# Attention and two MLPs on one core: the first MLP's Strassen products moved from its second matrix product to its first, over token tiles 1 and 2 together, with GpSimd splitting the second MLP's w_out blocks

### What does this kernel compute?

```
def _attn_ref(q, k, v):                     # B, H, S, D = 2, 8, 768, 64
    gamma = 1.0 - 2.0 ** (-5.0 - np.arange(H))
    for t in range(S):
        state = gamma[None, :, None, None] * state + np.einsum('bhd,bhe->bhde', k[:, :, t], v[:, :, t])
        y[:, :, t] = scale * np.einsum('bhd,bhde->bhe', q[:, :, t], state)

def _moe_ref(x, w_in, w_out, alpha):        # x: 1536 x 512, w_in: 512 x 2048, w_out: 2048 x 512
    h = x @ w_in
    g = np.maximum(h, 0.0) + alpha * np.minimum(h, 0.0)
    return g @ w_out

def _moe2_ref(x, w_in, w_out, a, b):
    h = x @ w_in
    P = a[0] + a[1]*h + a[2]*h*h + a[3]*h*h*h
    Q = 1.0 + np.abs(b[0]) * np.abs(h) + np.abs(b[1]) * h*h
    return (P / (Q + 1e-06)) @ w_out

def reference(**kwargs):
    x = attention output as 1536 rows (tokens) of 512
    return _moe2_ref(_moe_ref(x, ...), ...)
```

### What was edited?

Tile 0 stays plain, but with its own split w_out blocks that now stay in `w_out`. Tiles 1 and 2 are taken together in 8 iterations. In each, the first product for two hidden blocks and both tiles is a Strassen product: 7 products of 6 matmuls of 512 columns, from combinations of the tokens (`xc`, made beside tile 0) and of w_in (`w_sums`, `wc_hi`, `wc_lo`, made an iteration ahead). ScalarE copies four of the products out of PSUM, VectorE adds the others, both rectify, tile 1's second product (2 x 12 matmuls) follows one iteration behind, and tile 2's activations go to HBM (`kept_g`). A stage of 16 plain second products (12 matmuls each) for tile 2 follows, with the activations loaded again and split, beside the split of the second MLP's w_in. Its w_out blocks are split in the iterations, through one buffer `w2_parts` (high half by ScalarE, low half by GpSimd), and stored to HBM; all 16 are loaded again later. In the attention, only the units of tile 0 are split at once.

```diff
+            def keep_late(s):
+                sp.wait_ge(late_split, s + 1)
+                sp.dma_start(kept_w2[s], w2_parts[:, :, :].rearrange("p a c -> p (a c)").bitcast(F32)
+                             ).then_inc(late_kept, 16)
+            def keep_g2(i, row):
+                sp.wait_ge(g1_made, 4 * i + 3 + row)
+                sp.dma_start(kept_g[2 * i + row], h1(i, row, 2)).then_inc(g2_kept[2 * (i % 2) + row], 16)
...
+            def load_w2(s):
+                if s < 2:
+                    sp.wait_ge(wc_lo_ready, 4 * NP)
+                else:
+                    sp.wait_ge(w2_done, s - 1)
+                sp.dma_start(staged[:, 2 + s % 2, :].rearrange("p (k n) -> p k n", k=KC),
+                             w2_in[:, s * P:(s + 1) * P].rearrange("(k p) n -> p k n", p=P)
+                             ).then_inc(w2_loaded[s % 2], 16)
...
+            def late_hi_part(s):
+                act.wait_ge(late_raw[s % 2], 16 * (s // 2) + 16)
+                if s > 0:
+                    act.wait_ge(late_kept, 16 * s)
+                nc.scalar.activation(w2_parts[:, 0, :], staged[:, s % 2, :], ACT.Copy).then_inc(late_hi, 1)
...
+            for m in range(KC):
+                x2_hi(0, m)
+            for i in range(NP):
+                copy_product(i, 0)
+                if i > 0:
+                    rectify(i - 1, 3)
+                copy_product(i, 1)
+                rectify(i, 0)
+                copy_product(i, 2)
+                if i + 1 < NP:
+                    wc_hi(i + 1)
+                g1_hi(2 * i)
+                late_hi_part(2 * i)
+                rectify(i, 1)
+                copy_product(i, 3)
+                rectify(i, 2)
+                g1_hi(2 * i + 1)
+                late_hi_part(2 * i + 1)
+            rectify(NP - 1, 3)
+            for f in range(NF - 1):
+                g2_hi(f)
+                if f == 1:
+                    for m in range(KC):
+                        x2_hi(1, m)
+                w2_hi_part(f)
...
+            for i in range(NP):                      # VectorE
+                add(i, 1)
+                if i > 0:
+                    leaky(i - 1, 3)
+                add(i, 2)
+                if i + 1 < NP:
+                    w_sums(i + 1)
+                add(i, 3)
+                leaky(i, 0)
+                g1_lo(2 * i)
+                add(i, 4)
+                leaky(i, 1)
+                add(i, 5)
+                leaky(i, 2)
+                g1_lo(2 * i + 1)
+                add(i, 6)
...
+            def late_lo_part(s):                     # GpSimd
+                pool.wait_ge(late_hi, s + 1)
+                pool.tensor_tensor(w2_parts[:, 1, :], staged[:, s % 2, :], w2_parts[:, 0, :].bitcast(F32),
+                                   ALU.subtract).then_inc(late_split, 1)
+            wc_lo(0)
+            for i in range(NP):
+                if i + 1 < NP:
+                    wc_lo(i + 1)
+                late_lo_part(2 * i)
+                late_lo_part(2 * i + 1)
...
+            def product(i, m):                       # TensorE; 6 matmuls of 512 columns
+                w, slot, ready, sums, copies = ((4, 0, 1, 1, 2), (3, 1, 2, 3, 0), (1, 2, 3, 5, 0), (6, 0, 4, 0, 5),
+                                                (2, 3, 4, 6, 0), (0, 4, 4, 0, 7), (5, 4, 4, 0, 8))[m]
+                if i > 0 and sums:
+                    pe.wait_ge(added, 6 * (i - 1) + sums)
+                if copies and 4 * (i - 1) + copies > 0:
+                    pe.wait_ge(copied, 4 * (i - 1) + copies)
+                pe.wait_ge(wc_lo_ready, 4 * i + ready)
...
+            for i in range(NP):
+                for m in (M1, M2, M4, M7):
+                    product(i, m)
+                if i > 0:
+                    tile1_second(2 * i - 2)
+                product(i, M5)
+                product(i, M3)
+                if i > 0:
+                    tile1_second(2 * i - 1)
+                product(i, M6)
+            tile1_second(NF - 2)
+            tile1_second(NF - 1)
+            for f in range(NF - 3):
+                tile2_second(f)
+            pe.wait_ge(x2_lo_ready, 2 * KC)
+            pe.wait_ge(w2_done, 1)
+            l2_first(0, 0)
+            tile2_second(NF - 3)
...
```

More of the change, by code:

```diff
@@ L87, in build @@
             mask = ab("mask", [P, P])
+        w_out = sb("w_out", [P, NF, 2, HB], F32R)
         with ExitStack() as over:
@@ L90, in ob @@
                 return over.enter_context(nc.sbuf_tensor(name, shape, dt))
[L92 to L99, removed]
+            wc_even = ob("wc_even", [P, 7, 2, HT])
+            wc_odd = ob("wc_odd", [P, 5, 2, HT])
+            xc = ob("xc", [P, 5, 2, 2, TT])
         with ExitStack() as over:
[L101 to L104, removed]
+            wc_even_sum = ob("wc_even_sum", [P, 7, 2, HT], F32)
+            wc_odd_sum = ob("wc_odd_sum", [P, 5, 2, HT], F32)
+            xc_sum = ob("xc_sum", [P, 5, 2, 2, TT], F32)
         w_in = sb("w_in", [P, NF, 2, HB], F32R)
+        with ExitStack() as over:
+            x_top = ob("x_top", [P, KC, NTOK], F32)
         x_hi = sb("x_hi", [P, KC, NTOK], F32R)
@@ L110, in build @@
         staged = sb("staged", [P, 4, HB])
[L111 to L115, removed]
         g_hi = sb("g_hi", [P, 2, TT], F32R)
         g_lo = sb("g_lo", [P, 2, TT], F32R)
+        with ExitStack() as over:
+            below = ob("below", [P, 2, TT], F32)
+            w2_parts = ob("w2_parts", [P, 2, HB])
+            wc_odd_end = ob("wc_odd_end", [P, 2, 2, HT])
+        with ExitStack() as over:
+            ob("below_too", [P, 2, TT], F32)
+            ob("w2_parts_too", [P, 2, HB])
+            wc_odd_end_sum = ob("wc_odd_end_sum", [P, 2, 2, HT], F32)
         hsq = sb("hsq", [P, TT])
@@ L138, in build @@
         acc_ps = banks[:4]
-        h_ps = (banks[7], banks[6])
+        out_ps = banks[4:]
         g0_ps = (banks[4], banks[5])
[L141 to L145, removed]
+        h_ps = (banks[3], banks[2])
+        babs, den = banks[0], banks[1]
+        M1, M2, M4, M7, M5, M3, M6 = range(7)
+        SUMS = ((4, 5), (2, 4), (0, 2), (5, 7))
         table_ps = banks[7]
@@ L153, in token_half, with out_slot, in_slot, combos @@
             return slice(half * TT // 2, (half + 1) * TT // 2)
[L155 to L161, removed]
+        def out_slot(f):
+            return (f + NF - 5) % NF
+        def in_slot(f):
+            return (f + 2) % RING
         def l1_bank(n):
[L164 to L179, removed]
+            return banks[1 if n == 1 else 6 if n % 2 else 7]
+        def combos(i, first, last, part, sums=False):
+            even, odd, end = (wc_even_sum, wc_odd_sum, wc_odd_end_sum) if sums else (wc_even, wc_odd, wc_odd_end)
+            if i % 2 == 0:
+                return even[:, first:last, part, :]
+            if first >= 5:
+                return end[:, first - 5:last - 5, part, :]
+            return odd[:, first:last, part, :]
+        def m_bank(i, slot):
+            return banks[4 + (5 * i + slot) % 4][:, :]
+        def h1(i, row, tile):
+            src = (x_sum, x_top)[i % 2]
+            return src[:, 2 + row, T1] if tile == 1 else src[:, row, T2]
+        def g2_buffer(f):
+            return (x_sum, x_top)[f // 2 % 2][:, 2 + f % 2, T2]
+        raw_in = staged[:, 2:4, :].rearrange("p s (h c) -> p (s h) c", c=HT)
+        def token_half(half):
+            return slice(half * TT // 2, (half + 1) * TT // 2)
         consts_loaded = sem("consts_loaded")
@@ L189, in build @@
         v_loaded = [sem(f"v_loaded{i}") for i in range(3)]
-        wo_loaded = sem("wo_loaded")
-        wc_stored = sem("wc_stored")
-        wc_loaded = [sem(f"wc_loaded{i}") for i in range(2)]
+        x_kept = sem("x_kept")
+        in_loaded = [sem(f"in_loaded{i}") for i in range(2)]
+        in_hi = sem("in_hi")
+        in_done = sem("in_done")
+        wo_loaded = [sem(f"wo_loaded{i}") for i in range(2)]
+        wo_hi_ready = sem("wo_hi_ready")
+        wo_done = sem("wo_done")
+        raw_loaded = sem("raw_loaded")
+        wsum_made = sem("wsum_made")
+        wc_hi_ready = sem("wc_hi_ready")
+        wc_lo_ready = sem("wc_lo_ready")
+        xsum_made = sem("xsum_made")
+        xc_hi_ready = sem("xc_hi_ready")
+        xc_lo_ready = sem("xc_lo_ready")
+        late_raw = [sem(f"late_raw{i}") for i in range(2)]
+        late_hi = sem("late_hi")
+        late_split = sem("late_split")
+        late_kept = sem("late_kept")
+        late_loaded = [sem(f"late_loaded{i}") for i in range(4)]
+        w2_loaded = [sem(f"w2_loaded{i}") for i in range(2)]
+        w2_hi = sem("w2_hi")
+        w2_done = sem("w2_done")
+        h1_done = sem("h1_done")
+        h1_read = sem("h1_read")
+        below_made = sem("below_made")
         g0_hi_ready = sem("g0_hi_ready")
@@ new lines, in load_wo, with load_raw @@
+            def load_wo(f):
+                if f > 1:
+                    sp.wait_ge(wo_done, f - 1)
```

(166 more changed lines are left out.)

691 lines of the change are left out of this document (260 added, 431 removed).

### What does the profiler show before the change?

The page is one execution under the profiler, slowest core; times in us unless marked ns, Lnnn a source line. Parts: engine busy times, 40 slices in busy tenths (PEclk is TensorE's granted clock), DMA queues, the critical chain, the costliest instruction groups (busy, mean ns, idle before and its releaser), DMA issues.

```text
span 579.9 us, 9301 instructions
## 1 busy us (share of the span) xinstructions
PE 571.6 (99%) x3415; PEld 487.2 (84%) x3415; DVE 365.5 (63%) x561; ACT 361.6 (62%) x644; POOL 263.8 (46%) x220
## 2 busy tenths in 40 slices
PE   8999999999999999999999999999999999999997
PEld 7888788888899889999999888888888888888886
DVE  5777876663667576876676776655655545555544
ACT  3544424423555455565556888888787877787874
POOL 0045987853000000000001678787676776676773
PEclk9999999999999999999999999999999999999999
DMA  9998558765899988566572920000100000200002
GB/s 189 224 234 177 214 222 273 277 242 217 324 310 327 332 302 301 199 235 239 192 264 61 377 86 1 1 1 0 73 0 1 1 0 0 73 1 2 0 1 72
DMA packets 70696, 87.59 MB, mean 151 GB/s; under 512 B 42112, under 2 KB 58752, under 8 KB 67584
## 3 DMA queue, kind: packets, MB, share of 16 engines
q1 hardware_dynamic: 58032, 83.92, 43.6%
q10 hardware_dynamic: 12624, 3.15, 3.1%
HBM read 62.42 MB, written 24.64 MB: 150 GB/s over the span
## 4 chain that ended last, share of the span: by engine, by line
PE 95%; DMA 2%; DVE 1%; ACT 1%; issue 0%; POOL 0%; POOLq 0%
PE bank L1239 22%; PE bank L1125 15%; PE bank L1126 15%; PE bank L1127 15%; PE bank L1171 14%; PE bank L1148 8%; DMA raw_k<-in_k 2%; PE bank L1072 2%; PE bank L1112 1%; PE bank L1061 1%; PE bank L1179 1%; PE bank L1084 1%; PE bank L1258 1%; PE bank L1104 1%; DVE probs L682 0%; ACT qT L428 0%
## 5 line engine op out<-in xcount | busy, mean ns | idle before, releaser
L1023 POOL TENSOR_TENSOR upper<-upper,hsq 128x512 f32<-128x512 f32 x48 | 62.2, 1296 | 216.5 <-ACT upper L609 216.5
L1125 PE MATMUL bank<-x_hi,w_in 128*128 128x512 f32 (+1 forms) x384 | 150.4, 392 | 1.0 <-DVE bank L835 1.0
L1126 PE MATMUL bank<-x_lo,w_in 128*128 128x512 f32 (+1 forms) x384 | 149.8, 390 | 0.0
L1127 PE MATMUL bank<-x_hi,w_in 128*128 128x512 f32 (+1 forms) x384 | 149.4, 389 | 0.0
L1239 PE MATMUL bank<-w_out,g_hi 128*128 128x512 f32 x376 | 115.8, 389 | 0.0
L889 DVE SCALAR_TENSOR_TENSOR bank<-bank,guess 128x512 f32<-128x512 f32 (+1 forms) x48 | 33.0, 688 | 96.5 <-ACT guess L629 96.5
L1125 PEld LDWEIGHTS bank<-x_hi,w_in 128*128 128x128 f32 x384 | 72.2, 188 | 16.3 <-DVE bank L835 1.4
L1127 PEld LDWEIGHTS bank<-x_hi,w_in 128*128 128x128 f32 x384 | 72.1, 188 | 15.2
L1126 PEld LDWEIGHTS bank<-x_lo,w_in 128*128 128x128 f32 x384 | 72.2, 188 | 13.8
L1239 PEld LDWEIGHTS bank<-w_out,g_hi 128*128 128x128 f32 x376 | 70.6, 188 | 14.7
L1035 POOL TENSOR_TENSOR g_lo<-g,g_hi 128x512 fp32r<-128x512 f32 x47 | 63.4, 1349 | 28.2 <-ACT g_hi L571 28.2
(11 more groups left out here) (114 smaller groups left out, 916.5 us busy)
## 6 DMA issues: line engine op xcount, KB each, us to landing
wc_even<-kept_combinations SPq DMA_DIRECT2D x8, 1792.0 KB, 7.9
wc_odd<-kept_combinations SPq DMA_DIRECT2D x8, 1792.0 KB, 7.2
staged<-in_moe_w_in SPq DMA_DIRECT2D x32, 256.0 KB, 3.3
staged<-in_moe_w_out SPq DMA_DIRECT2D x32, 256.0 KB, 4.6
kept_combinations<-wc_even SPq DMA_DIRECT2D x4, 1792.0 KB, 6.1
kept_combinations<-wc_odd SPq DMA_DIRECT2D x4, 1792.0 KB, 6.7
kept_w<-w_out SPq DMA_DIRECT2D x13, 512.0 KB, 4.3
w_out<-kept_w SPq DMA_DIRECT2D x13, 512.0 KB, 5.3
```

The costliest lines, as they stand in the source:

```text
L1023: pool.tensor_tensor(upper[:, f % 2, :], upper[:, f % 2, :], hsq[:, :], ALU.mult).then_inc(p_half, 1)
L1125: nc.tensor.matmul(ps, hi, xh, start=kc == 0, stop=False)
L1126: nc.tensor.matmul(ps, hi, xl, start=False, stop=False)
L1127: last = nc.tensor.matmul(ps, lo, xh, start=False, stop=kc == KC - 1)
```

### What were the times without the change?

| | |
|---|---|
| median of three runs | 582.45 us |
| profiled execution: its own time, its span | 581.58 us, 579.9 us |
| busy TensorE / weight loads | 571.6 us (99%) / 487.2 us (84%) |
| busy VectorE / ScalarE / GpSimd | 365.5 / 361.6 / 263.8 us |
| chain that ended last | PE 95%, DMA 2%, VectorE 1%, ScalarE 1% |
| HBM traffic | 62.42 MB read, 24.64 MB written |

### What did the forecast say?

The prediction took TensorE to bound the kernel wherever the change acts. Its terms summed as 582.5 - 4 + 4.6 + 1.5 + 1.5, or 586 us, range 580 to 593.

### What happened to the run time?

Change in run time: +3.9%.

The changed kernel takes 605.16 us (median of 4 runs, 603.79 to 606.43) against 582.2 us before (also four runs): a ratio of 1.0394, with a 95% interval of 1.0365 to 1.0422. It is slower by about 23 us. The prediction had 586 us and a range that ended at 593.

What follows compares the result with a forecast made beforehand.

Steps and rivals of the forecast that it cites:

- Wide matmuls for narrow ones: Up to the second MLP: 672 narrow matmuls (80.0 us) become 336 wide ones (76.0 us), a gain of 4 us.
- The entry: First Strassen iteration: TensorE wants ScalarE's copy of M3 at 8.2 us, it ends near 12.8 us, 4.6 us idle.
- The later iterations: Strassen iterations after the first: M3's copy 0.6 us early, one w_out buffer with a 4.3 us store, about 1.5 us idle.
- Tile 2's stage: Tile 2's second products: loading and splitting w_in blocks leaves no slack, a further 1.5 us idle.
- The steady rate: Tile 2's stage: about 5.4 us for two w_in blocks of buffer against two 5.4 us steps, behind the 1.5 us idle.
- The way to the other side: Whole kernel: engine order absorbs all waits but half the first, lighter attention gives 1 us, 580 us; faster by over 0.3%: 0.2.

### Why was the prediction wrong?

The prediction said 4 us gained by wide matmuls, 4.6 us lost at the entry of the Strassen stage, 1.5 us in its later iterations and 1.5 us in tile 2's stage, 586 us in all. The kernel took 605.16 us, 23 us more than before. The direction was right, the size was not. Below, an excess is the time of a stretch beyond what TensorE's matmuls in it take back to back, at 0.2266 us each.

**The main cause** is a loop between GpSimd, a store and ScalarE in the iterations of the Strassen stage. GpSimd spent 5.4 us on the low halves of the next w_in combinations before the 1.7 us for the low half of a w_out block of the second MLP; the block's store took another 3.0 to 3.9 us; and ScalarE, which reuses the one buffer, waited for that store (17.3 us in 7 waits) with the next copy out of PSUM behind it in its order. An iteration took 17.2 us where TensorE's 66 matmuls take 14.95, which costs 13.7 us in the six iterations from the second's last product to the eighth's. With a second place for the high half alone, so that ScalarE needn't wait, the kernel took 593.77 us, 11.4 less; with GpSimd's order of the same operations turned round and nothing else, 595.57 us, 9.6 less. What held the iterations up was the store of w_out blocks that no matmul needs before the second MLP. The loop is 11.4 of the 23 us; the rest is lost at the two ends of the stage and, in a smaller piece, in the iterations, as the steps below say.

**Step by step.**

- *Wide matmuls for narrow ones, 4 us.* Right in sign, a little small: TensorE's work in the part up to the second MLP went from about 179.7 to 174.0 us, 5.7 us. The 256-column matmul had cost 0.122 us (174.3 us for 672 of them and 408 wide ones), not the 0.119 of the prediction. It divided 50 us by the 317 matmuls that start in them, which gives 10.4 us for a pair of steps; from pair to pair the trace has 10.53 us (259.46 to 269.99).
- *The entry, 4.6 us.* The prediction had the first iteration's last product M6 wait for ScalarE's copy of M3, and it did, for 4.0 us. Two things were missed. TensorE's clock fell behind it: the granted clock is 1.00 in the microsecond from 155 us, 0.91 in the next and 0.50 from 157 us on, the lower of its two levels, 1.2 GHz, and came back to 1.00 at 164 us, after work had resumed at 158. About 2.8 us more were lost so, and from the stage's start to M6 of the second iteration 7.0 us were lost in all. And the entry isn't one late copy: with that copy put sooner the time was 605.65 us, since the next iteration then waited 3.3 us for VectorE's fifth addition. What would remove both waits was not tried.
- *The later iterations, 1.5 us.* This is the step that failed: 13.7 us. The prediction summed ScalarE's operations (12 us in 15), saw the single buffer and the length of its store (4.3 us), and set them side by side. Neither was too small: ScalarE was busy 10.2 us in an iteration of 17.2, and a store landed 3.1 us after its issue (median). The prediction did not follow the turn of the buffer: GpSimd's order, the 1.3 to 1.75 us of each of its operations, the store, and what stands behind ScalarE's wait. Part of it is not the store: with the store wait gone an iteration still takes 15.7 us, 4.3 us over six, and with the low halves on VectorE, where ScalarE doesn't wait for the store either, 16.5 us. The waits that are left are ScalarE's for VectorE's additions and TensorE's for ScalarE's copies, so this rest seems to lie in the exchange between the two engines. No run tested that, and its cause stays open.
- *Tile 2's stage, 1.5 us.* From M6 of the eighth iteration to the second MLP's second products 8.8 us were lost, and not by the steady rate of w_in blocks, as the prediction had it, but at the start of tile 2's second products. SyncE issued the loads of the activations only at 285.5 us, behind the last store, which waited for GpSimd, and behind two w_in loads; TensorE was idle for 6.5 us and resumed at 1.2 GHz (granted clock 0.50 from 290 us, 1.00 again from 297), which cost some 2.0 us more (10 matmuls in 4.3 us). With the activations loaded sooner the kernel took 601.88 us: that wait shrank to 0.45 us, but 3.7 us of waiting appeared a little later, because now the w_in loads were late and ScalarE splits a w_in block between two activations. With both kinds of load sooner, together with the second place for the high half and the sooner copy of M3, the stretch took 61.3 us against 61.2 of work, where with the second place alone it had taken 69.0. The steady rate cost nothing.
- *The way to the other side, 580 us.* It needed the engines' order to absorb the waits, and it did not. The attention has four of its 12 units split at once, not six, and the Strassen stage started 0.5 us sooner, not 1. Even with three edits together (the second place, the sooner copy of M3, the sooner loads) the kernel took 586.4 us.

The three excesses, 7.0, 13.7 and 8.8 us, less the 5.7 saved and 0.5 at the start, give the 23.3 us by which the second MLP starts later. The second MLP itself is unchanged. Taking the low halves off GpSimd was no remedy: on VectorE they gave 602.29 us, hardly better, though the wait for the store was gone, while GpSimd with its order turned round gave 595.57.

### What carries over to other kernels?

An engine with free time is still the wrong place for background work if an in-order wait for it stands ahead of work that the bottleneck needs: for each buffer, follow one turn from write to store to reuse through all engines' orders, with every operation that stands in between, and compare its length with the bottleneck's period. Give a buffer whose reuse is waited for by a busy engine a second place, or let that wait stand on an engine with nothing urgent behind it. At the seam of two stages, look at the DMA queue's order as well as the engines', and count an idle gap of several microseconds on TensorE with the slower matmuls that follow it.

### What did the runs show of the hardware?

VectorE and GpSimd slow each other down. VectorE's subtraction of 128x512 from two SBUF tensors took 0.68 us with GpSimd idle and 1.78 us beside GpSimd's, which itself took 1.74 us. Alone, GpSimd's took 1.28 us (in the changed kernel, at 181.58 us, with VectorE idle). VectorE's leaky rectifier, 0.751 us in a stretch of the kernel before in which GpSimd did nothing, had a mean of 0.89 us in the changed kernel's iterations. The additions with one operand in PSUM kept their 0.68 us in the same iterations; two that ran wholly beside GpSimd, at 190.46 and 193.40 us, took 0.67 (from 160 to 280 us of the changed kernel; the last two numbers of a line's middle part are busy us and mean ns):

```profile
L887 DVE TENSOR_TENSOR x_top<-x_top,bank 128x512 f32<-128x512 f32 x23 | 15.7, 681 | 15.3 <-ACT x_top L588 15.3
...
L894 DVE SCALAR_TENSOR_TENSOR x_top<-below,alpha_neg,x_top 128x512 f32<-128x512 f32 x14 | 12.5, 891 | 8.5 <-ACT x_top L598 8.5
```

The Trainium skill, in "GPSIMD Engine Reference", section "Specifications", says that GpSimd shares its SBUF interfaces with VectorE, with contention for VectorE's instructions that have two SBUF inputs. The traces agree, with 1.78 against 0.68 us, and the additions with one SBUF input show none.

TensorE's granted clock fell to 0.50 in both idle gaps of the changed kernel, the one of 4.0 us and the one of 6.5 us, and each time came back only after it had worked for several microseconds (from 157.94 to about 163.6 us, and from 292.6 to about 296.4):

```profile
155.00:156.00 1.00, 0.00 (x0) 0.00 (x0) 1.00 (x2) 0.17 (x1) 1.00 (x2) 1.00 0.00 0
156.00:157.00 1.00, 0.00 (x0) 0.00 (x0) 0.22 (x1) 0.75 (x2) 1.00 (x2) 0.91 0.00 0
157.00:158.00 1.00, 0.06 (x1) 0.06 (x1) 0.57 (x1) 0.89 (x2) 1.00 (x2) 0.50 0.00 0
162.00:163.00 1.00, 1.00 (x4) 0.81 (x3) 0.29 (x1) 0.00 (x0) 0.00 (x0) 0.50 0.83 286
163.00:164.00 1.00, 1.00 (x4) 0.77 (x4) 0.00 (x0) 0.93 (x2) 0.22 (x1) 0.68 1.01 299
164.00:165.00 1.00, 1.00 (x6) 0.82 (x5) 0.00 (x0) 1.00 (x3) 1.00 (x1) 1.00 0.90 297
```

With the activations loaded sooner, the gap of 3.7 us ended at 293.98 us with the clock still at 1.00; it was 0.69 from 295 us and 0.50 from 296, when TensorE was at work again.

At the lower level a matmul of 512 columns starts every 0.43 us (6 of them from 160.66 to 163.22), at the upper one every 0.2266 us. The 13 matmuls from 157.94 to 163.65 us took 5.7 us where they would take 2.9. The Trainium skill, in "TensorE: Matmul & The Clock Gate", section "What's actually happening", gives 1.2 GHz for an idle, cold engine. The trace agrees, by the 0.50 of those stretches.
